# Routing change in a fused attention, top-1 MoE and MLP kernel: the first three slot tiles are gathered by token, and part of a weight conversion is moved

### What does this kernel compute?

```python
# q, k, v: (2, 8, 768, 64); w_gate: (512, 8); w1: (8, 512, 1024); w2: (8, 1024, 512)
attn_out = attention(q, k, v, mask=q_bucket == k_bucket)      # 16 heads
x = attn_out.transpose(0, 2, 1, 3).reshape(1536, 512)
logits = x @ w_gate
expert_idx = argmax(logits, axis=1)                            # one of 8 experts
gate_w = softmax(logits)[arange(N), expert_idx]
for e in range(8):
    mask = expert_idx == e
    out[mask] = gate_w[mask, None] * (relu(x[mask] @ w1[e]) @ w2[e])
return elu(out @ w_in) @ w_out                                 # 512 -> 2048 -> 512
```

### What does the change do?

The finished attention rows are also stored to DRAM in token order (`x_tokens`) with three DMAs. After the slots are known, VectorE compares each token's slot with the 128 slots of slot tile k, for k = 0, 1, 2; the result is a one-hot array (`is_slot`, 128x768 twice per k), and 12 small matmuls per k with the token numbers give for each slot its token (`rows_of`). GpSimd then gathers those rows from `x_tokens` straight to SBUF (`x_direct`), and only after these three gathers issues the 12 scatters, which feed slot tiles 3 to 18. The gate weight and token number of tiles 0 to 2 (`early_info`) are still read from `x_slots`, once all scatters have landed. Chunks 0 and 1 of expert 1 are split while VectorE does the routing arithmetic, before GpSimd's gathers; the other six follow the scatters. From expert 2 on, the split of the first-layer chunks waits for the hidden layer of the slab's last tile, and only the second-layer chunks wait for that tile's output. In attention, the finishing matmuls of a head move from slot 5 to slot 4 of the next head. Some routing steps on VectorE use two-tensor forms with constant tensors.

```diff
+    DIRECT = 3
+    EARLY = 2
...
+    x_tokens = nc.dram_tensor("x_tokens", (TT * P, DM), F32, kind="Internal").ap()
+    x_token_rows = x_tokens.rearrange("(t p) d -> p t d", p=P)
...
+    x_slot_rows = x_slots.rearrange("(t p) d -> p t d", p=P)
...
+        slot_of, c = place("slot_of", [P, P], F32, c)
+        token_parts, c = place("token_parts", [P, TT, 2], BF16, c)
+        rows_of, c = place("rows_of", [P, DIRECT], U32, c)
+        early_info, c = place("early_info", [P, DIRECT, 2], F32, c)
+        none, c = place("none", [P, ST], F32, c)
+        last_expert, c = place("last_expert", [P, ST], F32, c)
+        tiny, c = place("tiny", [P, TT], F32, c)
...
-        x_rows, c = place("x_rows", [P, TT, XC], F32, max(c, keep_end + 34 * 1024))
+        x_rows, c = place("x_rows", [P, TT, XC], F32, max(c, keep_end + 37 * 1024))
+        x_direct, direct_end = place("x_direct", [P, DIRECT, DM], F32, c)
+        part_i, _ = place("part_i", [P, TT + P], I32, c)
...
+        is_slot, o4 = place("is_slot", [P, DIRECT, TT, P], BF16, names["hid"][0])
+        assert o4 <= expert_end
...
@@ -250,7 +269,7 @@
 
         RT_SHIFTED, RT_CHOSEN = 3, 7
         TURN_AT = [2, 5, 8, 11]
-        FINISH_AT = 5
+        FINISH_AT = 4
         UNROLLED_FROM = 10
         CHUNKS = 4 + 4 * (HEADS - 1) + HEADS
 
...
@@ -370,7 +389,15 @@
                     if not (isinstance(before, int) and before + c < 4):
                         sp.wait_ge(w_ready, before + c - 3 + W_START)
                     elif c == 2:
+                        early_rows = slice(QT, TT)
+                        sp.wait_ge(prep_moved, CHUNKS - 1)
+                        sp.dma_start(x_token_rows[:, early_rows, 0:DM - D], x_rows[:, early_rows, 0:DM - D]).then_inc(x_stored, 16)
+                        sp.wait_ge(prep_moved, CHUNKS)
+                        sp.dma_start(x_token_rows[:, early_rows, DM - D:DM], x_rows[:, early_rows, DM - D:DM]).then_inc(x_stored, 16)
+                        sp.wait_ge(rt, 1)
+                    if isinstance(before, int) and before == 0 and c == 4 + EARLY:
                         sp.wait_ge(scattered, 16 * TT)
+                        sp.dma_start(early_info[:], x_slot_rows[:, 0:DIRECT, DM:XC]).then_inc(info_in, 16)
                     load_stage(sp, c % 4, *tiles_of(c))
 
             def load_expert(w1_e, w2_e, before):
...
             g.iota(iota_i[:, m_i:m_i + TT], pattern=[[S, B], [1, QT]], base=0, channel_multiplier=QT).then_inc(rt_const, 1)
+            g.iota(part_i[:, 0:TT], pattern=[[0, TT]], base=0, channel_multiplier=1).then_inc(rt_const, 1)
+            g.iota(part_i[:, TT:TT + P], pattern=[[1, P]], base=0, channel_multiplier=0).then_inc(rt_const, 1)
             g.memset(before[:], 1.0).then_inc(rt_const, 1)
-            pool.wait_ge(rt_const, 5)
...
@@ -472,50 +501,66 @@
 
             g.tensor_copy(jv[:, 1:], iota_i[:, ST + 1:n_i])
             g.memset(jv[:, 0:1], -1.0)
+            g.tensor_copy(token_parts[:, :, 0], part_i[:, 0:TT])
+            g.tensor_copy(token_parts[:, :, 1], iota_i[:, ST:n_i])
+            g.tensor_copy(slot_of[:], part_i[:, TT:TT + P])
+            g.memset(none[:], 0.0)
+            g.memset(last_expert[:], float(E - 1))
+            g.memset(tiny[:], 1e-9)
             g.tensor_copy(ev[:], iota_i[:, n_i:m_i]).then_inc(rt_const, 1)
 
+            pool.sem_inc(w_ready, W_START)
+
+            def convert_hi(c, done, at):
+
+                b = c % 4
+                wait_apart(stage_in[b], (done // 4) * 32 + (c // 4) * 32 + 32 + (EC * 32 if b == 0 else 0))
+                g.tensor_scalar(wh[:, ds(at + c * CH, CH)], stages[b].rearrange("p m f -> p (m f)"), 1.0, 1.0, ALU.mult, ALU.mult).then_inc(conv_hi, 1)
+
+            def convert_lo(c, done, at):
+                wait_apart(conv_hi, done + c + 1)
+                g.tensor_tensor(wl[:, ds(at + c * CH, CH)], stages[c % 4].rearrange("p m f -> p (m f)"),
+                                wh[:, ds(at + c * CH, CH)].bitcast(F32), ALU.subtract).then_inc(w_ready, 1)
+
+            def convert(done, at, first=0, end=EC, upto=None):
+
+                def free(c):
+                    if upto is not None and c == 0:
+                        wait_apart(hid_moved, upto * 2 + 1)
+                    if upto is not None and c == KC:
+                        wait_apart(y_made, upto + 1)
+
+                free(first)
+                convert_hi(first, done, at)
+                for c in range(first, end):
+                    if c + 1 < end:
+                        free(c + 1)
+                        convert_hi(c + 1, done, at)
+                    convert_lo(c, done, at)
+
             pool.wait_ge(prep_moved, CHUNKS)
+            convert(0, EC * CH, end=EARLY)
             pool.wait_ge(slots_clear, 16 * ST)
             g.tensor_copy(x_rows[:, :, DM + 1], iota_i[:, m_i:m_i + TT]).then_inc(tokens_set, 1)
             pool.wait_ge(tokens_set, 1)
+            pool.wait_ge(x_stored, 16 * 3)
+            for k in range(DIRECT):
+                pool.wait_ge(rows_made, k + 1)
+                g.indirect_dma_start(out=x_direct[:, k], out_offset=None, in_=x_tokens,
+                                     in_offset=bass.IndirectOffsetOnAxis(ap=rows_of[:, k:k + 1], axis=0)).then_inc(direct_in[k], 16)
             pool.wait_ge(rt_pos, 1)
             for t in range(TT):
                 g.indirect_dma_start(out=x_slots, out_offset=bass.IndirectOffsetOnAxis(ap=pos[:, t:t + 1], axis=0),
                                      in_=x_rows[:, t], in_offset=None).then_inc(scattered, 16)
-
-
-            pool.sem_inc(w_ready, W_START)
-
-            def convert_hi(c, done, at):
-
-                b = c % 4
-                wait_apart(stage_in[b], (done // 4) * 32 + (c // 4) * 32 + 32 + (EC * 32 if b == 0 else 0))
-                g.tensor_scalar(wh[:, ds(at + c * CH, CH)], stages[b].rearrange("p m f -> p (m f)"), 1.0, 1.0, ALU.mult, ALU.mult).then_inc(conv_hi, 1)
-
-            def convert_lo(c, done, at):
-                wait_apart(conv_hi, done + c + 1)
-                g.tensor_tensor(wl[:, ds(at + c * CH, CH)], stages[c % 4].rearrange("p m f -> p (m f)"),
-                                wh[:, ds(at + c * CH, CH)].bitcast(F32), ALU.subtract).then_inc(w_ready, 1)
-
-            def convert(done, at):
-
-                convert_hi(0, done, at)
-                for c in range(EC):
-                    if c + 1 < EC:
-                        convert_hi(c + 1, done, at)
-                    convert_lo(c, done, at)
-
-            convert(0, EC * CH)
+            convert(0, EC * CH, first=EARLY)
             pool.wait_ge(rt_plan, 1)
             with pool.Fori(1, E // 2) as pair:
                 for odd in range(2):
                     e = pair * 2 + odd
                     upto = pool.value_load(tiles_upto[0:1, ds(e - 2, 1)], min_val=0, max_val=ST)
-                    wait_apart(y_made, upto + 1)
-                    convert((e - 1) * EC, odd * (EC * CH))
+                    convert((e - 1) * EC, odd * (EC * CH), upto=upto)
             upto = pool.value_load(tiles_upto[0:1, E - 2:E - 1], min_val=0, max_val=ST)
-            wait_apart(y_made, upto + 1)
-            convert((E - 1) * EC, 0)
+            convert((E - 1) * EC, 0, upto=upto)
             pool.wait_ge(y_made, ST + 1)
             convert(E * EC, EC * CH)
 
...
@@ -627,6 +672,13 @@
             mm(ps_p[:, 0:TT * E], ones[:], flat, start=True, stop=True).then_inc(rt_count, 1)
 
 
+            found = [ps_t[:, 0, 0:2], ps_t[:, 1, 0:2], ps_p[:, 0:2]]
+            for k in range(DIRECT):
+                for t in range(TT):
+                    if t % QT == 0:
+                        pe.wait_ge(slots_marked, k * 2 + t // QT + 1)
+                    last = mm(found[k], is_slot[:, k, t], token_parts[:, t], start=t == 0, stop=t == TT - 1)
+                last.then_inc(rows_found, 1)
             pe.wait_ge(rt_plan, 1)
 
             def expert(t):
...
@@ -639,11 +691,16 @@
                 return mm(to, x_hi, wl[:, w], start=False, stop=stop)
 
             def turn_xg(t):
-                pe.wait_ge(xg_in, t * 16 + 16)
+                direct = isinstance(t, int) and t < DIRECT
+                if direct:
+                    pe.wait_ge(direct_in[t], 16)
+                else:
+                    pe.wait_ge(xg_in, t * 16 - (DIRECT - 1) * 16)
                 if not (isinstance(t, int) and t == 0):
                     pe.wait_ge(xg_lo, t)
+                rows = x_direct[:, t] if direct else xg
                 for k in range(KD):
-                    last = nc.tensor.transpose(ps_o[:, k * P:(k + 1) * P], xg[:, k * P:(k + 1) * P], ident[:])
+                    last = nc.tensor.transpose(ps_o[:, k * P:(k + 1) * P], rows[:, k * P:(k + 1) * P], ident[:])
                 last.then_inc(xg_turned, 1)
 
             def hidden(t, odd, half, slab):
...
@@ -654,7 +711,7 @@
                 last.then_inc(hid_made, 1)
 
             def turn_hidden(t, half):
-                pe.wait_ge(hid_moved, t * 2 + half + 1)
```

(108 more changed lines are left out.)

### Where does the old version spend its time?

One profiled execution on the slowest core, in us unless ns is written; L12 is line 12 of the kernel. 1 busy time (PEld: TensorE's weight loads), 2 busy tenths in 40 slices (PEclk: granted clock), 3 DMA queues, 4 the chain that ended last, 5 costly groups with the idle time before them and its releaser, 6 DMA issues.

```text
span 843.5 us, 13824 instructions
## 1 busy us (share of the span) xinstructions
PE 783.1 (93%) x4070; PEld 660.5 (78%) x4071; DVE 404.8 (48%) x732; ACT 335.7 (40%) x683; POOL 381.6 (45%) x464
## 2 busy tenths in 40 slices
PE   5899999999999408999999999999999999999996
PEld 4798989898988407888888778888888888888885
DVE  5888888888888601221222222224333444343332
ACT  5777777777787201221222222212222222222221
POOL 3334433443344179499999999619100100010001
PEclk9999999999999858999999999999999999999999
DMA  6576574364343056466666857603000100010001
GB/s 158 125 182 176 132 195 118 94 154 118 104 121 105 0 182 204 125 188 191 210 192 191 250 181 208 224 25 113 12 13 13 51 0 1 1 51 0 1 1 50
DMA packets 70740, 94.06 MB, mean 112 GB/s; under 512 B 32048, under 2 KB 34096, under 8 KB 70704
## 3 DMA queue, kind: packets, MB, share of 16 engines
q1 hardware_dynamic: 61376, 74.99, 32.0%
q10 hardware_dynamic: 7408, 12.29, 4.8%
q0 software_dynamic: 1920, 6.31, 1.9%
HBM read 59.57 MB, written 16.29 MB: 90 GB/s over the span
## 4 chain that ended last, share of the span: by engine, by line
PE 62%; issue 15%; POOL 8%; DVE 5%; DMA 5%; ACT 2%; SPq 1%; POOLq 1%; DVEq 1%; ACTq 0%
PE ps_s L637 9%; PE ps_s L639 9%; PE ps_s L638 9%; PE ps_t L723 5%; PE ps_t L725 5%; PE ps_t L724 5%; PE ps_t L586 4%; POOL w_hi L493 3%; PE ps_o L602 3%; PE ps_o L603 3%; POOL w_lo L497 3%; PE ps_s L571 2%; PE ps_s L572 2%; PE ps_p L551 2%; DVE stats L975 2%
## 5 line engine op out<-in xcount | busy, mean ns | idle before, releaser
L526 POOL DMA_INDIRECT out_dram<-out_sb,token_of x12 | 11.6, 969 | 234.8 <-ACT out_sb L878 232.0
L808 ACT ACTIVATE probs<-ps_s,stats 128x768 f32<-128x768 f32 x96 | 95.2, 992 | 33.7 <-POOL stats L444 33.3
L988 DVE TENSOR_TENSOR pt_lo<-ps_t,pt_hi 128x384 fp32r<-128x384 f32 x192 | 97.0, 547 | 9.8 <-ACT pt_hi L799 9.4
L975 DVE TENSOR_REDUCE stats<-ps_s 128x1 f32<-128x768 f32 x96 | 91.6, 954 | 15.9 <-PE ps_s L572 14.5
L799 ACT ACTIVATE pt_hi<-ps_t 128x384 fp32r<-128x384 f32 x192 | 83.7, 491 | 26.4 <-PE ps_t L586 25.4
L497 POOL TENSOR_TENSOR w_lo<-late_stage,w_hi 128x1024 fp32r<-128x1024 f32 x36 | 87.6, 2452 | 0.0
L586 PE MATMUL ps_t<-ident,probs 128*128 128x128 f32 x576 | 82.5, 277 | 5.0 <-DVE pt_lo L988 5.0
L497 POOL TENSOR_TENSOR w_lo<-stage,w_hi 128x1024 fp32r<-128x1024 f32 x36 | 87.2, 2421 | 0.0
L442 POOL TENSOR_SCALAR stats<-stats 128x1 f32<-128x1 f32 x96 | 21.2, 220 | 142.7 <-DVE stats L975 142.6
L586 PEld LDWEIGHTS ps_t<-ident,probs 128*128 128x128 f32 x576 | 66.2, 140 | 16.8 <-DVE pt_lo L988 14.1
L637 PE MATMUL ps_s<-w_hi,gT_hi 128*128 128x512 f32 x192 | 76.9, 400 | 0.0
(11 more groups left out here) (161 smaller groups left out, 1663.8 us busy)
## 6 DMA issues: line engine op xcount, KB each, us to landing
stage<-in_moe_w_dram SPq DMA_DIRECT2D x72, 256.0 KB, 3.0
late_stage<-in_moe_w_dram SPq DMA_DIRECT2D x56, 256.0 KB, 3.5
key_hi_hi<-query_hi_mask SPq DMA_DIRECT2D x30, 192.0 KB, 3.9
x_slots<-x_rows SPq DMA_DIRECT2D x19, 257.0 KB, 5.3
xg<-x_slots ACTq DMA_DIRECT2D x19, 257.0 KB, 4.1
y_dense<-y_sb ACTq DMA_DIRECT2D x19, 256.5 KB, 3.9
raw_qk<-in_q_dram SPq DMA_DIRECT2D x16, 192.0 KB, 3.2
raw_v<-in_v_dram SPq DMA_DIRECT2D x16, 192.0 KB, 2.5
```

What stands on the lines that cost most here:

```text
L808: a(probs[:, s % 4].rearrange("p (h c) -> p h c", h=2), ps_s[:, 2 * (s % 2):2 * (s % 2) + 2, 0:HW], ACT.Exp, bias=stats[:, 2, c], scale=st ...
L975: v_.tensor_reduce(stats[:, 0, c], ps_s[:, 2 * (s % 2):2 * (s % 2) + 2, 0:HW], AX.XY, ALU.max).then_inc(max_found, 1)
L988: v_.tensor_tensor(pt_lo[gb][where], ps_t[:, half, 0:HW].rearrange("p (t c) -> p t c", c=P), pt_hi[gb][where].bitcast(F32), ALU.subtract). ...
```

### How fast was the old version?

| | before |
|---|---|
| median of 3 runs | 847.28 us (845.6 to 847.92) |
| profiled execution, its own time | 845.25 us, span 843.5 us |
| TensorE (PE) busy | 783.1 us, 93% of the span |
| GpSimd (POOL) busy | 381.6 us, 45% |
| VectorE (DVE) busy | 404.8 us, 48% |
| ScalarE (ACT) busy | 335.7 us, 40% |
| w_lo split on POOL, 128x1024 | 2452 and 2421 ns each (by source buffer) |
| w_hi split on POOL, 128x1024, 295 to 560 us | 1077 and 1079 ns each |
| mean granted TensorE clock | 0.976 |

### What happened to the run time?

Faster: a run takes 1.6% less time than it did.

The changed kernel takes 833.27 us (median of 4 runs, 832.11 to 835.08) against 847.03 us before: a ratio of 0.984 with a 95% interval of 0.982 to 0.986, 13.8 us less, with an interval of 11.6 to 15.4 us. The profiled execution took 832.83 us instead of 845.25, its span is 830.9 us instead of 843.5, so that the traces differ by 12.4 us.

The account below looks back on a forecast made before the run. TensorE was taken as nearly always busy after the change, with GpSimd's weight splitting right behind and setting the pace around 460 to 500 us. GpSimd's shift gave 847.3 - 11.7, about 835.5 us, range 829 to 841 us.

Parts of the forecast that it names:

- The first turn of slot tile 0 comes 13.5 us earlier: Routing to expert stage, TensorE: with gathered rows the first turn comes at about 303 instead of 316.5 us.
- the 4.4 us from the gather's issue to the turn: Routing: tile 0's gather, issued near 298.2 us, lands some 4.4 us later, near 302.6, by the last scatter's issue and landing.
- The early split is free: Routing, GpSimd: two chunks, 6.9 us, are already split in its 8 us wait for `pos`.
- way to slower: Finishing matmuls wait 1 us in each of 16 heads, splitting and routing steps stretch each other: 851 us; slower, chance 0.05.
- The smaller of two shifts reaches the end: Expert stage: GpSimd sets the pace around 460 to 500 us, so its 11.7 us shift counts, not TensorE's 13.5.
- Freeing the slab by layers helps GpSimd not to wait: Before expert 2: with TensorE earlier and the slab freed by layers, GpSimd's 10.6 us wait for expert 0's tiles goes.
- The late gate values of tile 0: Expert stage, tile 0: gate values come only after the scatters, may cost TensorE 1 to 2 us, hidden by GpSimd's pace.
- The finish in attention at slot 4 is worth nothing: Attention: the finish at slot 4 was put at nothing, within 3 us either way.
- a wait for ScalarE's copy: Attention, part of the slower case: finishing matmuls wait for the copy one slot earlier, 1 us in each of 16 heads.
- The sum, 11.7 us less: Whole kernel: 847.3 - 11.7, about 835.5 us, from GpSimd starting expert 2 about 11.7 us earlier.

### Why was the prediction right, and where two of its steps were wrong?

The main cause of the gain: GpSimd starts to split expert 2's weights 12.0 us earlier, at 338.7 instead of 350.6 us, and from that moment to the last slot tile's output it is 216 us (215.6 to 217.0) in every version that was run. In the kernel before, GpSimd waited 10.6 us for expert 0's tiles, because their rows came late through scatter and load; there TensorE's first turn set GpSimd's start. In the changed kernel GpSimd doesn't wait, and its own work sets it. Taken apart, the gathers alone gave 6.4 us (839.3 against 845.7 us), moving the finishing products one slot earlier alone gave 4.5 us (842.2 against 846.7 us), and the early split of two weight chunks gave 2.5 us on top of both (833.3 with it, 835.8 us without). Together that is 13.4 us, and one step after the other gives the same: 6.4 us with the gathers, 10.9 with the finish too, 13.4 with the early split; 13.8 were measured, with an interval of 11.6 to 15.4. The parts hold in this order only: the early split without the gathers cost 4.7 us.

- **The first turn of slot tile 0 comes 13.5 us earlier, near 303 us.** It came at 303.04, but for two reasons that cancelled. Attention ended 4.5 us earlier (281.8 instead of 286.3 us), which the forecast had put at nothing; and the routing chain was 4.5 us longer than reckoned, since three of its steps took 5.56 us instead of 1.09. Counted from attention's last row write the turn came after 21.3 us; the forecast's 303 less 286.3 is 16.7. With the early split left out it came 16.8 us after that write, so that part of the sum was good for a kernel without the stretched steps. Within it, the 4.4 us from the gather's issue to the turn isn't what the rows give (the last scatter is issued at 309.31 and the load that waits for it at 312.75, 3.4 us); 4.39 was measured, with a first gather issue of 1.88 us, and 3.8 us where that issue took 1.22. That this mark was hit to 0.1 us is luck.
- **The early split is free, since GpSimd waits there anyway.** This step failed. GpSimd had the time, but its running split held up three of VectorE's steps with two inputs in SBUF, by 4.5 us in all. Alone in the kernel before, the early split made it 4.7 us slower. The forecast had named such a stretch only as a part of its way to slower, and had put no number on it in the sum. With one input of each such step in PSUM the stretch was gone and the time fell from 832.9 to 826.7 us, 1.6 us of it from an earlier end of attention.
- **The smaller of two shifts reaches the end, GpSimd's 11.7 us and not TensorE's 13.5.** Right. With the gathers alone the first turn moved by 14.0 us, the time by 6.4. With the early split left out of the changed kernel, TensorE began 2.8 us earlier and the kernel took 2.5 us longer, with 8.1 instead of 2.3 us of waits for split weights. That GpSimd's shift came out near the 11.7 us, at 12.0, rests on the same two errors as the first turn: counted from attention's last row write its start came after 56.9 us, where the forecast had 52.6.
- **Freeing the slab by layers helps GpSimd not to wait.** It wasn't needed: with the old wait put back the kernel took 833.35 us. Earlier tiles alone were enough.
- **The late gate values of tile 0 may cost TensorE 1 to 2 us.** They cost it nothing that shows: from the first hidden product on, its waits in the expert stage's main groups were for split weights and one short one for the hidden layer.
- **The finish in attention at slot 4 is worth nothing, within 3 us, and a wait for ScalarE's copy might make it slower.** This term was mis-sized: alone in the kernel before it was worth 4.5 us (3.3 to 5.7), and the kernel with the finish put back took 5.8 us more. The copy was no obstacle: TensorE's idle time ahead of the finishing products, from 10 to 260 us, grew from nothing to 1.0 us in all, not by 1 us per head. Where the 4.5 us come from stays open: the wait ahead of the transposes fell from 3.9 to 0.7 us, but a new one of 2.2 us appeared elsewhere. The gain didn't show in the sum, because the stretched routing steps took the same 4.5 us back.
- **The sum, 11.7 us less.** GpSimd's start on expert 2 moved by 12.0 us, the last slot tile's output by 12.5, the profiled executions by 12.4 and the medians by 13.8. The difference of 1.4 us is within what single executions of one kernel differ by (832.1 to 835.1, and 845.3 to 847.9 us). The size of the gain is right by the mechanism named for the experts; that it isn't several us off is luck, since two errors of 4.5 us cancelled.

### What carries over to other kernels?

When two engines keep close pace, as TensorE and the engine that prepares its weights do here, reckon the new start of both and take the smaller shift; an earlier start of the faster one turns into waits. Idle time of GpSimd isn't free while VectorE runs a chain of short dependent steps that read two SBUF tensors: look at what each step reads, and put one input into PSUM or the work elsewhere. A forecast mark that is hit exactly should still be counted from the mark before it, or two errors that cancel stay hidden. A mark that always keeps the same distance to the end need not be the cause: look for a version in which the rival mark moves by another amount.

### What did the runs show of the hardware?

A VectorE step with two SBUF inputs that was issued while GpSimd ran a split (1.05 us for a high part, 2.3 us for a low part) ended only after that split had ended: `chosen` was issued at 287.25 us and took 2.31 us, as the pair of splits ended at 289.13. Such a step that fell between two splits, issued at 283.35 us, took its usual 0.26 us. A reduction with one input in the same stretch took its usual 0.25 us, and the steps with one input in PSUM took 0.26 to 0.58 us. The Trainium skill states this on the page SBUF — State Buffer, section Who interferes with whom: VectorE's second SBUF input comes through a port that GpSimd's reads use, and whoever is first holds it for the whole instruction, while a reduction never contends. The traces agree on both counts.

The other direction shows in a smaller number. GpSimd's first gather issue runs beside VectorE's marking of slot tile 2. It took 1.88 us in the six profiles in which both inputs of the marking lie in SBUF, and 1.22 us in the two in which one lies in PSUM. That the marking holds it up fits these numbers; it was not tested by itself.

Keeping small tensors in PSUM cost next to nothing: steps of 128x96 took 0.26 us from either memory, and the marking of 2x768 elements took 1.82 us with the slots in PSUM and 1.83 us with them in SBUF. An indirect gather of 128 rows of 2 KB needed 5.3 us from its indices to TensorE's first turn (`rows_of` made at 297.70, turn at 303.04), and 4.7 us in the kernel with the short first issue; the issue itself started 0.95 us after the index was made.
